# Token blocks of 512 instead of 384, with attention regrouped to 64 queries and 96 keys

**Profile.** The page is one execution under the profiler, slowest core; times in us unless marked ns, Lnnn a source line. Parts: engine busy times, 40 slices in busy tenths (PEclk is TensorE's granted clock), DMA queues, the critical chain, the costliest instruction groups (busy, mean ns, idle before and its releaser), DMA issues.

```text
span 1325.1 us, 20144 instructions
## 1 busy us (share of the span) xinstructions
PE 1311.4 (99%) x7520; PEld 1227.3 (93%) x7520; DVE 576.3 (43%) x1086; ACT 460.4 (35%) x922; POOL 51.9 (4%) x42
## 2 busy tenths in 40 slices
PE   7899999999999999999999999999999999999999
PEld 6899999999999999999999999999999999999998
DVE  7774655445546545455355332232322322232322
ACT  3655434334344443444556222121212122121211
POOL 2651000000000000000000000000000000000000
PEclk9999999999999999999999999999999999999999
DMA  4642101111111111111144101010101001010000
GB/s 143 174 119 75 37 26 64 30 36 46 44 53 36 43 46 39 34 38 61 53 127 131 40 1 48 0 47 0 47 0 47 0 0 47 0 47 0 24 0 24
DMA packets 29660, 60.58 MB, mean 46 GB/s; under 512 B 3328, under 2 KB 7424, under 8 KB 29632
## 3 DMA queue, kind: packets, MB, share of 16 engines
q1 hardware_dynamic: 25680, 48.41, 12.0%
q10 hardware_dynamic: 3952, 11.80, 2.3%
HBM read 47.62 MB, written 12.58 MB: 45 GB/s over the span
## 4 chain that ended last, share of the span: by engine, by line
PE 97%; DVE 2%; DMA 1%; ACT 1%; issue 0%; SPq 0%; POOL 0%; ACTq 0%; DVEq 0%
PE bank L352 17%; PE bank L354 17%; PE bank L353 16%; PE bank L375 7%; PE bank L377 7%; PE bank L376 7%; PE bank L421 5%; PE bank L422 5%; PE bank L420 5%; PE bank L321 5%; PE bank L341 4%; PE bank L331 2%; DMA stage<-w 0%; DVE s_sb L620 0%; DVE hid L666 0%
## 5 line engine op out<-in xcount | busy, mean ns | idle before, releaser
L352 PE MATMUL bank<-x_hi,w_hi 128*128 128x384 f32 x1184 | 405.7, 343 | 0.0
L354 PE MATMUL bank<-x_hi,w_lo 128*128 128x384 f32 x1184 | 397.4, 336 | 0.0
L353 PE MATMUL bank<-x_lo,w_hi 128*128 128x384 f32 x1184 | 396.4, 335 | 0.0
L352 PEld LDWEIGHTS bank<-x_hi,w_hi 128*128 128x128 f32 x1184 | 222.3, 188 | 10.2
L353 PEld LDWEIGHTS bank<-x_lo,w_hi 128*128 128x128 f32 x1184 | 222.5, 188 | 3.1
L354 PEld LDWEIGHTS bank<-x_hi,w_lo 128*128 128x128 f32 x1184 | 222.2, 188 | 0.0
L375 PE MATMUL bank<-hid_hi,w_hi 128*128 128x384 f32 x512 | 178.6, 349 | 0.3 <-DVE hid_lo L676 0.3
L377 PE MATMUL bank<-hid_hi,w_lo 128*128 128x384 f32 x512 | 172.2, 336 | 0.0
L376 PE MATMUL bank<-hid_lo,w_hi 128*128 128x384 f32 x512 | 172.2, 336 | 0.0
L729 DVE TENSOR_TENSOR hid<-bank,act_a 128x384 f32<-128x384 f32 x96 | 53.5, 557 | 261.3 <-ACT act_a L575 261.3
L575 ACT ACTIVATE act_a<-bank 128x384 f32<-128x384 f32 x96 | 47.2, 492 | 239.0 <-PE bank L354 238.9
(11 more groups left out here) (65 smaller groups left out, 1429.8 us busy)
## 6 DMA issues: line engine op xcount, KB each, us to landing
stage<-w SPq DMA_DIRECT2D x68, 256.0 KB, 2.7
k_sb<-k_t SPq DMA_DIRECT2D x32, 256.0 KB, 3.1
v_sb<-v_t SPq DMA_DIRECT2D x32, 256.0 KB, 2.6
q_sb<-q_t SPq DMA_DIRECT2D x32, 192.0 KB, 2.5
x_scratch<-y_sb ACTq DMA_DIRECT2D x8, 768.0 KB, 3.3
x_raw<-x_scratch SPq DMA_DIRECT2D x8, 768.0 KB, 4.3
out<-y_sb ACTq DMA_DIRECT2D x7, 768.0 KB, 3.5
out<-y_sb SPq DMA_DIRECT2D x3, 256.0 KB, 2.1
```

The lines of the kernel that those rows point to most:

```text
L352: nc.tensor.matmul(ps, hi, x_hi[:, k, :], start=(k == 0), stop=False)
L353: nc.tensor.matmul(ps, hi, x_lo[:, k, :], start=False, stop=False)
L354: last = nc.tensor.matmul(ps, lo, x_hi[:, k, :], start=False, stop=(k == DK - 1))
```

**Old kernel.**

| | before |
|---|---|
| median time of 3 runs | 1327.29 us |
| span of the profiled execution | 1325.1 us |
| TensorE matmul busy | 1311.4 us (99%), 7520 instructions |
| TensorE weight load busy (overlaps) | 1227.3 us (93%) |
| VectorE busy | 576.3 us (43%) |
| ScalarE busy | 460.4 us (35%) |
| GpSimd busy | 51.9 us (4%) |
| mean DMA rate | 46 GB/s |
| chain of waits, TensorE's share | 97% |

**Task.**

```python
for c in range(S // 32):
    q_c = q[:, :, 32*c : 32*c + 32]
    k_full = concat([mem_k, k[:, :, max(0, 32*c - 16) : min(S, 32*c + 40)]])
    v_full = concat([mem_v, v[:, :, max(0, 32*c - 16) : min(S, 32*c + 40)]])
    scores = q_c @ k_full.T / sqrt(D)
    a = exp(scores - max(scores)); a = a / (sum(a) + 1e-9)
    out[:, :, 32*c : 32*c + 32] = a @ v_full
x = out as [3072 tokens, 512]
r = maximum(x @ w_in, 0)                       # w_in 512 x 2048
x = (s * r * r + b) @ w_out                    # w_out 2048 x 512
g = x @ w_gate                                 # 512 x 1536
y = (g * sigmoid(g) * (x @ w_val)) @ w_out2    # w_val 512 x 1536, w_out2 1536 x 512
```

**Change tried.** A block has 512 tokens, so there are 6 blocks; matmuls that had 384 moving columns have 512. A group has 64 queries and 96 keys, and a block 8 groups. The scores of two groups stand one under the other in 128 partitions (a pack), and the two heads of a pair are done together: their score matmuls alternate, reading partitions 0 to 63 and 64 to 127 of q and k, and so do their output matmuls, writing partitions 0 to 63 and 64 to 127. Softmax works on 128 partitions and 768 elements, in place, once for each pair of heads. Relu and square both write the hidden buffer. Q, k and v have one buffer each, the weight staging has 3 instead of 4, and all loops over blocks are written out. Inputs are laid out on the host to match.

```diff
+
+
+GQ = 2 * CHUNK
 GK = N_MEM + LEFT + GQ + RIGHT
-TB = SEQ // 2
+TB = 512
 NG = TB // GQ
+NPACK = NG // 2
+SK = NPACK * GK
 NB = BATCH * SEQ // TB
 NT = TB // P
 NPAIR = HEADS // 2
 MASKED = -1.0e30
 SCALE = 1.0 / HD ** 0.5
...
+PACK_KINDS = ["inner", "inner", "inner", "last", "first", "inner", "inner", "inner"]
+MASK_AT = [4, 2, 0]
+
+
+S_STEP = [0, 4, 8, 12]
+T_STEP = [2, 6, 10, 14]
+O_STEP = [3, 7, 11, 15]
...
+            q_sb = sb("q_sb", [P, TB], F32, att)
+            k_sb = sb("k_sb", [P, NG * GK], F32, att)
+            v_sb = sb("v_sb", [GK, 2, NG, HD], F32, att)
+            s_sb = sb("s_sb", [P, 2 * SK], F32, att)
+            pt_sb = sb("pt_sb", [GK, 2, TB], F32, att)
...
-            def scores(blk, h, bank):
-
-                pair, at = h // 2, HD * (h % 2)
-                if h % 2 == 0:
-                    pe.wait_ge(qk_in[pair % 2], 32 * (2 * blk + pair // 2 + 1))
+            def scores(n, banks):
+
+                pe.wait_ge(qk_in, 32 * (n + 1))
+                for pack in range(NPACK):
+                    for half in range(2):
+                        g = 2 * pack + half
+                        for head in range(2):
+                            last = nc.tensor.matmul(
+                                banks[half * GQ:(half + 1) * GQ, head, pack * GK:(pack + 1) * GK],
+                                q_sb[head * HD:(head + 1) * HD, g * GQ:(g + 1) * GQ],
+                                k_sb[head * HD:(head + 1) * HD, g * GK:(g + 1) * GK],
+                                start=True, stop=True)
+                last.then_inc(scores_ready, 1)
+
+            def transposes(n, banks):
+                wait_probs(pe, n)
+                probs = s_of(n // NPAIR, n % NPAIR)
+                for head in range(2):
+                    for pack in range(NPACK):
+                        at = head * SK + pack * GK
+                        last = nc.tensor.transpose(banks[0:GK, head, pack * P:(pack + 1) * P],
+                                                   probs[:, at:at + GK], ident[:, :])
+                last.then_inc(pt_ready, 1)
+
+            def outputs(n, bank):
+                pe.wait_ge(pt_taken, n + 1)
+                pe.wait_ge(v_in, 16 * (n + 1))
                 for g in range(NG):
-                    last = nc.tensor.matmul(bank[0:GQ, g * GK:(g + 1) * GK],
-                                            q_sb[at:at + HD, pair % 2, g * GQ:(g + 1) * GQ],
-                                            k_sb[at:at + HD, pair % 2, g * GK:(g + 1) * GK],
-                                            start=True, stop=True)
-                last.then_inc(scores_ready, 1)
-
-            def transposes(blk, h, bank):
-
-                wait_probs(pe, HEADS * blk + h)
-                for g in range(NG):
-                    last = nc.tensor.transpose(bank[:, g * GQ:(g + 1) * GQ], p_of(blk, h)[:, g, :], ident[:, :])
-                last.then_inc(pt_ready, 1)
-
-            def output(blk, h, bank):
-
-                pair, at = h // 2, HD * (h % 2)
-                pe.wait_ge(pt_taken, HEADS * blk + h + 1)
-                if h % 2 == 0:
-                    pe.wait_ge(v_in[pair % 2], 16 * (2 * blk + pair // 2 + 1))
-                for g in range(NG):
-                    last = nc.tensor.matmul(bank[at:at + HD, g * GQ:(g + 1) * GQ],
-                                            v_sb[:, pair % 2, h % 2, g, :],
-                                            pt_sb[:, h % 2, g * GQ:(g + 1) * GQ], start=True, stop=True)
+                    for head in range(2):
+                        last = nc.tensor.matmul(bank[head * HD:(head + 1) * HD, g * GQ:(g + 1) * GQ],
+                                                v_sb[:, head, g, :], pt_sb[:, head, g * GQ:(g + 1) * GQ],
+                                                start=True, stop=True)
                 last.then_inc(o_ready, 1)
...
+                    if with_attention and f in S_STEP:
+                        pair = S_STEP.index(f)
+
+                        if pair or later(t):
+                            pe.wait_ge(o_taken, first + pair - NPAIR)
+                        scores(first + pair, att_ps)
+                    if with_attention and f in O_STEP:
+                        outputs(first + O_STEP.index(f), att_ps[:, 0, :])
                     if f >= 2:
                         y_add(t, f - 2)
...
+                    if with_attention and f in T_STEP:
+                        transposes(first + T_STEP.index(f), att_ps)
                 y_add(t, NF1 - 2)
                 y_add(t, NF1 - 1)
...
+            scores(0, first_s_ps[0])
+            scores(1, first_s_ps[1])
+            for pair in range(NPAIR):
+                if pair + 2 < NPAIR:
+                    pe.wait_ge(scores_taken, pair + 1)
+                    scores(pair + 2, first_s_ps[pair % 2])
+                if pair == 0:
+                    pe.wait_ge(ident_in_sem, 16)
+                else:
+                    pe.wait_ge(pt_taken, pair)
+                transposes(pair, first_t_ps)
+                if pair >= 2:
+                    pe.wait_ge(x_ready, pair - 1)
+                outputs(pair, first_o_ps[pair % 2])
+            for t in range(NB):
+                mlp1_block(t, t < NB - 1)
+            for t in range(NB):
...
+            def exp(n):
+                act.wait_ge(shifted, n + 1)
+                scores = s_of(n // NPAIR, n % NPAIR)
+                nc.scalar.activation(scores, scores, ACT.Exp, scale=SCALE).then_inc(exp_ready, 1)
+
+            def take_pt(n, banks):
+                act.wait_ge(pt_ready, n + 1)
+                if n:
+                    act.wait_ge(o_ready, n)
+                nc.scalar.copy(pt_sb[:, :, :], banks[0:GK, :, :]).then_inc(pt_taken, 1)
+
+            def take_o(n):
+                act.wait_ge(o_ready, n + 1)
+                act.wait_ge(x_ready, n - NPAIR + 1)
+                nc.scalar.copy(x_raw[:, n % NPAIR, :], att_ps[:, 0, :]).then_inc(o_taken, 1)
```

More of the change, by code:

```diff
@@ L39 @@
 EPS = 1e-9
-assert GK == P and NG * GQ == TB
 PIECE = 512
 N1, N2 = 2 * NF1, 3 * NF2
-STAGES = 4
+STAGES = 3
 EXTRA = N2 - N1
[L51 to L66, removed]
+PACK_KINDS = ["inner", "inner", "inner", "last", "first", "inner", "inner", "inner"]
[3 more added lines that the diff above has]
+O_STEP = [3, 7, 11, 15]
 def place2(n):
@@ L129, in build, with later, s_of @@
         with att:
[L130 to L140, removed]
+            q_sb = sb("q_sb", [P, TB], F32, att)
[3 more added lines that the diff above has]
+            pt_sb = sb("pt_sb", [GK, 2, TB], F32, att)
+            mask = sb("mask", [P, len(PACK_KINDS) * GK], F32, att)
+            ident = sb("ident", [P, P], F32, att)
+            row_max = sb("row_max", [P, 2, 2 * NPACK], F32, att)
+            row_sum = sb("row_sum", [P, 2, 2 * NPACK], F32, att)
+            row_inv = sb("row_inv", [P, 2, 2 * NPACK], F32, att)
         w_hi_extra = sb("w_hi_extra", [P, EXTRA, PIECE], F32R)
         w_lo_extra = sb("w_lo_extra", [P, EXTRA, PIECE], F32R)
[L147 to L158, removed]
+        act_a = sb("act_a", [P, 2, TB], F32)
+        def later(blk):
+            return blk > 0
+        first_s = [s_sb[:, :], y_sb[:, 0:2 * SK], y_sb[:, 2 * SK:4 * SK],
+                   hid[:, :, :].rearrange("p a t -> p (a t)")[:, 0:2 * SK]]
+        def s_of(blk, pair):
+            return s_sb[:, :] if later(blk) else first_s[pair]
         def piece(which, n):
@@ L164, in piece @@
             return main[:, at, :] if at < N1 else extra[:, at - N1, :]
[L166 to L172, removed]
+        ps = ctx.enter_context(nc.psum_tensor("ps", [P, 8, 512], F32))
+        y_ps, h_ps, att_ps = [ps[:, i, :] for i in range(4)], [ps[:, i, :] for i in (4, 5)], ps[:, 6:8, :]
+        first_s_ps, first_t_ps = [ps[:, 2:4, :], ps[:, 4:6, :]], ps[:, 6:8, :]
+        first_o_ps = [ps[:, i, :] for i in (0, 1)]
+        out_ps, gate_ps, val_ps = ([ps[:, i, :] for i in banks] for banks in (range(4), (4, 5), (6, 7)))
+        mask_in_sem = [sem(f"mask_in_sem{i}") for i in range(2)]
         ident_in_sem = sem("ident_in_sem")
         sb_in = sem("sb_in")
-        qk_in = [sem(f"qk_in{i}") for i in range(2)]
-        v_in = [sem(f"v_in{i}") for i in range(2)]
+        qk_in = sem("qk_in")
+        v_in = sem("v_in")
         stage_in = [sem(f"stage_in{i}") for i in range(STAGES)]
@@ L216, in build, with wait_probs @@
         m_used = sem("m_used")
-        def wait_probs(engine, head):
-            if isinstance(head, int) and head < ON_POOL:
-                engine.wait_ge(first_probs_ready, head + 1)
+        def wait_probs(engine, n):
+            if n < NPAIR:
+                engine.wait_ge(first_probs_ready, n + 1)
             else:
-                engine.wait_ge(probs_ready, head + 1 - ON_POOL)
+                engine.wait_ge(probs_ready, n + 1 - NPAIR)
         out_v = out.rearrange("(t i p) d -> t p i d", i=NT, p=P)
@@ L230, in _, with load_qk, load_v @@
         def _(sp):
[L231 to L238, removed]
```

(221 more changed lines are left out.)

209 lines of the change are left out of this document (70 added, 139 removed).

**Effect.** The edit saved 6.4% of the run time.

The kernel after takes 1242.0 us (median of 4 runs, 1241.15 to 1242.18) against 1327.48 us before (median of 4 runs). The ratio is 0.9357, 95% interval 0.9345 to 0.9368: 85.5 us, or 6.4%, faster.

A forecast was written before the change was run, and what follows sets the result against it. The prediction took TensorE to bound the kernel: from 1327.48 us, attention 52 us less (148 to 96), large products about 0 and the start, 0 to 10 us more, counted at 0, gave 1275 us, range 1250 to 1314 us.

The forecast's parts named there:

- TensorE bounds the kernel, and VectorE and ScalarE stay covered: Whole kernel: TensorE is busy throughout the steady stretches; waits of VectorE and ScalarE stay hidden because a step lasts longer.
- So there is no fixed cost for fewer matmuls to save: Large products: time is 0.45 ns per column at both widths and total columns are unchanged, so about 0 us.
- Attention at 148 us before: Attention of later blocks before the change: 21.2 us per block, over 7 blocks 148 us.
- 96 us after: Attention of later blocks after the change: 68 us of scores and outputs plus about 28 us, 52 us less.
- Overlap of neighbours, at 0.65 of the time for scores and outputs alike: Attention matmuls: neighbours in different partition or output halves may overlap, cutting 105 us to 68; an estimate no row shows.
- Transposes and switches from 45 to 28 us: Attention: fewer, longer groups cut transposes and switches between shapes from 45 to about 28 us.
- Start 0 to 10 us longer: Kernel start: 512 tokens instead of 384 at half rate, roughly paid for by overlap: 0 to 10 us more.
- Unrolling gives TensorE nothing: Loops over blocks: writing them out gives TensorE nothing, as it isn't idle at the block edges.

**Why the prediction was wrong.**

The main cause of the outcome is that small attention matmuls of different array quarters run side by side (a quarter is one input half of 64 partitions with one output half). With the order alone undone, so that neighbours mostly stay in one quarter, the kernel took 1290.4 us instead of 1242.0 us: 48 of the 85.5 us, as a lower bound. The forecast of 1275 us had this cause and made it too small, put a second gain, fewer large matmuls, at nothing, and left out most of the longer start. The first two misses make the kernel faster than forecast and the third slower, so it is luck that the number came out nearer than its parts.

- **TensorE bounds the kernel, and VectorE and ScalarE stay covered: right.** TensorE's share of the chain of waits is 96%, and it is busy throughout every stretch from the second block on. One wait of 1.95 us for ScalarE's copy of the transposed probabilities fell into the first block, and the kernel before had one of 1.70 us there.
- **"So there is no fixed cost for fewer matmuls to save", about 0 us for the large products: wrong, and the step that failed by kind.** It compared nine 512-column matmuls with the 384-column ones of the same step. Those nine started 231 ns apart, slower than 512 columns are in an unmixed stream. In stretches of one shape, 384 columns take 173.2 ns and 512 columns 226.8 ns, and with the gate and value products cut into 256 columns they took 120.0 ns: 0.417 ns per column and 13 ns besides. That cut, with 1728 matmuls more, cost 21.8 us. The change has 1344 fewer, so this is worth 1344 x 13.4 ns = 18 us. Layer two, which has no attention, got 10.9 us shorter with the same columns, and its 576 fewer matmuls give 7.7 us of that. The other 3 us are of the slow starts next to a change of shape; why they are slow isn't settled.
- **Attention at 148 us before, counted as a block with it less one without, times 7: right as a method; 96 us after: wrong.** The same count gives 13.2 us per block after, 66 us over the 5 blocks with attention. With the order undone it is 20.8 us per block, where the old cost at 512 tokens would be 28.3 us, so not all of this gain hangs on the order.
- **Overlap of neighbours, at 0.65 of the time for scores and outputs alike: the term that was mis-sized, and the largest miss.** By columns and the prices of the kernel before, the 32 score instructions of a pair of heads would take 3.12 us, and they took 0.82 us, a factor of 0.26; the 32 output instructions took 1.08 us against 2.14 us, 0.50. The forecast missed that scores alternate in two ways: two heads in different input halves, and two groups in different output halves, so four are in the array at once. Late in a run of scores 8 instructions add 0.16 us, 20 ns each, where within one quarter they start 80 ns apart. With only the output halves alternating scores took 1.20 us, and in order by quarters 1.96 us. Outputs use 96 input partitions and alternate only in output halves, so two run at once. Over 20 pairs scores came to 16 us instead of 41 and outputs to 22 instead of 28. The old prices were also too high by the filling at the start of each run of 8 (130 ns for a score instruction; about 110 ns apart within a run).
- **Transposes and switches from 45 to 28 us: right.** 66 less 16 and 22 is 28 us.
- **Start 0 to 10 us longer: wrong, 16.3 us.** The first product starts at 52.9 us instead of 36.6 us. The overlap did pay for the instructions: 32 scores took 1.6 us, at the half rate that was forecast, and TensorE is busy for 21.7 us of the start instead of 28.1. What was left out is waiting: it idles 31.2 us there instead of 8.5. By what ended them, 14.6 us of the waits are for GpSimd's normalisation and 12.2 us for k, against 3.6 us (GpSimd or VectorE) and 4.7 us before; the other 4.4 us are mostly for ScalarE's copy of the transposed probabilities, against 0.2 us. Q and k now have one buffer, so the load of the second pair is issued at 6.2 us, once the first scores are done, and the third after the second. All four normalisations, of 768 elements, are on GpSimd, but each is only 1.5 us.
- **Unrolling gives TensorE nothing: right.** The kernel before with its loops written out took 1327.1 us, ratio 1.0004.

On the start, the chain of waits of the kernel after shows what stands ahead of the first normalisation (start us, us, what; L288 scores, L272 normalisation, L301 transposes):

```profile
11.90 3.24 DMA k_sb<-k_t
15.27 1.59 PE ps L288 x32
16.89 0.96 DVE y_sb L547
17.85 0.86 DVE row_sum L564
...
20.75 1.48 POOL s_sb L272
22.37 1.93 PE ps L301 x8
```

VectorE takes the first pair's sum (L564) only behind the mask of the third pair's scores (L547), which wait for the third load of k. So part of what is booked to GpSimd hangs on the loads too. How much a second buffer or another order on VectorE would give back wasn't tried.

The sum: attention of the later blocks 148 to 66 us, -82; products -21 (8 blocks of 66.56 us to 6 of 87.05 us in layer one, from block start to block start without attention, and 10.9 us in layer two); start +16; first block of layer one +2. That is -85 us; the spans differ by 84.9 us and the medians by 85.5. The 2 us of the first block are not waits, of which it has 1.95 us now and had 2.12 us: about its first ten products start 0.43 us apart, half their later rate, where those of the kernel before had their full rate from the first block's start. Against the forecast, attention came out 30 and the products 21 us better, the start (at 0 in the 1275 us) 16 and the first block 2 us worse: 33 us together, which is 1275 less 1242.

The Trainium skill, in TensorE: Matmul & The Clock Gate, section "Part 3: Packing small matmuls — row/col tiling", tells of matmuls at different tile positions running concurrently in the array, and its measured speedups are larger for packing in rows and columns together (10.6 for 16 tiles) than in rows alone (3.07 for 4). The runs agree that both ways add up: 0.82 us with both alternations, 1.20 us with the output halves alone, 1.96 us by quarters. The Trainium skill's TensorEngine Tiling (Array Packing), section "Key Properties", says that different tiles can execute weight loads and matmuls in parallel. The scores with the four quarters in turn, 64 input partitions by 64 output partitions each, are the case of its 64x64 tiles, and the trace agrees, with 20 ns per instruction against 80 ns within one quarter.

**What to carry to other kernels.**

When small matmuls fill only part of the array, look at which input and output partitions neighbouring instructions use, and order them so that consecutive ones differ in both: here the same instructions cost 26 ns in one order and 61 ns in another. Read the cost per column from stretches of a single shape and from at least two widths; a fixed cost of 13 ns is invisible in a step that mixes shapes. And price the start by its waits, not by its instructions: with one buffer each, the loads of q and k came to stand in line behind the scores.

**What the runs showed of the hardware.**

- Score instructions with 64 inputs and 64 outputs overlap in four quarters of the array: 32 of them take 0.82 us in turn, 1.20 us in turn by output half, and 1.96 us with 8 at a time in one quarter. Within one quarter they start 80 ns apart, in turn 20 ns.
- Output instructions (96 inputs, 64 outputs, 64 columns) overlap by output half: 32 take 1.08 us in turn and 1.83 us half by half.
- A 128x128 matmul of the split type costs one cycle per column at 2.4 GHz and 13 ns more, at 256, 384 and 512 columns. The Trainium skill's TensorE: Matmul & The Clock Gate, section "Back-to-back issue gap", gives N/2.4 + 2.5 ns for an isolated gap, by which 512 columns would take 216 ns, and about 131 ns for 512 columns in a stream of weight loads and matmuls. Measured in such a stream are 226.8 ns, and the measurement decides.
- In the first stretch TensorE's instructions ran at about half their later rate (1.6 us against 0.82 us for 32 scores, 0.43 us against 0.23 us for a 512-column product) although the granted clock is 1.00 there. The faster rate is the 2.4 GHz level by the slope above. The products reached it at about 57 us; in the kernel before the small matmuls did at about 30 us, after a start in which TensorE idled much less.
- In the first block the half rate came back once: from 74.5 to 77.5 us products started 0.43 us apart, after the wait of 1.95 us, and here the profile does show it, with a granted clock of 0.68 in the window from 72.7 to 78.0 us. The wait alone doesn't decide it: with the attention order undone the same wait, 1.97 us, was followed by products at full rate.
